# Half of an expert's first product with split rows as the stationary operand, in a fused attention and expert kernel

**Profiler page.** One profiled execution on the slowest core, in us unless ns is written; L12 is line 12 of the kernel. 1 busy time (PEld: TensorE's weight loads), 2 busy tenths in 40 slices (PEclk: granted clock), 3 DMA queues, 4 the chain that ended last, 5 costly groups with the idle time before them and its releaser, 6 DMA issues.

```text
span 654.3 us, 11181 instructions
## 1 busy us (share of the span) xinstructions
PE 634.8 (97%) x3479; PEld 564.5 (86%) x3479; DVE 387.4 (59%) x728; ACT 371.4 (57%) x574; POOL 368.2 (56%) x259
## 2 busy tenths in 40 slices
PE   8799999999999999999999999999999989999996
PEld 7689999999999989788888888888878878999995
DVE  6677777686867776443335777337776354654452
ACT  3466777777777779544445665446656352434440
POOL 2467898898989874265555444554444643222321
PEclk9899999999999999999999999999999989999999
DMA  7767788795959653254354544464445566999700
GB/s 166 149 131 160 164 190 171 159 196 138 231 128 221 144 140 90 56 161 128 112 141 149 160 128 160 128 224 130 145 132 173 159 248 221 403 401 347 252 31 25
DMA packets 97981, 111.17 MB, mean 170 GB/s; under 512 B 36867, under 2 KB 63715, under 8 KB 97952
## 3 DMA queue, kind: packets, MB, share of 16 engines
q1 hardware_dynamic: 95390, 105.94, 58.3%
q10 hardware_dynamic: 962, 1.78, 1.3%
q0 software_dynamic: 1600, 3.10, 1.2%
HBM read 76.57 MB, written 13.45 MB: 138 GB/s over the span
## 4 chain that ended last, share of the span: by engine, by line
PE 56%; issue 20%; POOL 12%; DVE 4%; DMA 3%; ACT 2%; SPq 1%; POOLq 1%; DVEq 0%; ACTq 0%
PE value_ps L693 12%; PE bank L891 9%; POOL wo_lo L1565 7%; PE bank L903 7%; PE work_ps L654 5%; PE bank L763 5%; PE score_ps L672 4%; POOL wi_lo L1561 4%; PE score_ps L675 4%; DVE half_max L1217 2%; DMA q_lm<-shift_rows 1%; PE work_ps L639 1%; PE bank L772 1%; PE bank L774 1%; PE bank L773 1%
## 5 line engine op out<-in xcount | busy, mean ns | idle before, releaser
L1532 POOL TENSOR_TENSOR probs_lo<-probs,probs_hi 128x772 fp32r<-128x772 f32 x84 | 159.5, 1902 | 39.3 <-ACT probs L989 39.2
L1565 POOL TENSOR_TENSOR wo_lo<-raw_rows,wo_hi 128x512 fp32r<-128x512 f32 x48 | 62.0, 1293 | 91.2 <-ACT wo_hi L1057 91.2
L1217 DVE TENSOR_REDUCE half_max<-work_ps 128x1 f32<-128x384 f32 x184 | 98.5, 553 | 23.7 <-PE work_ps L654 18.6
L987 ACT ACTIVATE probs_hi<-score_ps 128x768 fp32r<-128x768 f32 x96 | 78.4, 816 | 54.2 <-PE score_ps L675 53.5
L1561 POOL TENSOR_TENSOR wi_lo<-raw_rows,wi_hi 128x512 fp32r<-128x512 f32 x48 | 70.5, 1469 | 42.4 <-ACT wi_hi L1010 40.2
L1311 DVE TENSOR_TENSOR gf<-bank,sig 128x512 f32<-128x512 f32 x48 | 33.2, 691 | 100.8 <-ACT sig L1069 100.7
L1069 ACT ACTIVATE sig<-bank 128x512 f32<-128x512 f32 x48 | 28.7, 598 | 105.7 <-PE bank L763 105.6
L989 ACT ACTIVATE probs<-score_ps 128x768 f32<-128x768 f32 x96 | 77.8, 811 | 0.0
L772 PE MATMUL bank<-wo_hi,g_hi 128*128 128x512 f32 x188 | 73.1, 389 | 0.0
L773 PE MATMUL bank<-wo_lo,g_hi 128*128 128x512 f32 x188 | 73.1, 389 | 0.0
L774 PE MATMUL bank<-wo_hi,g_lo 128*128 128x512 f32 x188 | 73.1, 389 | 0.0
(11 more groups left out here) (178 smaller groups left out, 1290.3 us busy)
## 6 DMA issues: line engine op xcount, KB each, us to landing
w_raw<-in_moe_w SPq DMA_DIRECT2D x8, 2048.0 KB, 11.2
raw_rows<-in_moe_w_in SPq DMA_DIRECT2D x48, 256.0 KB, 2.8
raw_rows<-in_moe_w_out SPq DMA_DIRECT2D x48, 256.0 KB, 2.7
w_raw<-in_moe_w SPq DMA_DIRECT2D x16, 512.0 KB, 3.5
w_more<-in_moe_w SPq DMA_DIRECT2D x4, 2048.0 KB, 10.6
q_hh<-hi_rows SPq DMA_DIRECT2D x30, 192.0 KB, 3.6
expert_rows<-pad_rows SPq DMA_DIRECT2D x19, 257.0 KB, 4.5
raw_q<-in_q SPq DMA_DIRECT2D x16, 192.0 KB, 4.2
```

The source lines that it names most:

```text
L987: act.activation(probs_hi[s % RING][:, :, 0:HALF], score_ps[s % 2][:, :, 0:HALF], ACT.Exp, scale=float(D) ** -0.5)
L1217: dve.tensor_reduce(half_max[a][:, x, h:h + 1], ps, AX.X, ALU.max).then_inc(work_free, 1)
L1532: pool.tensor_tensor(probs_lo[s % RING][:], probs[s % 2][:], probs_hi[s % RING][:].bitcast(F32), ALU.subtract).then_inc(probs_ready, 1)
L1565: pool.tensor_tensor(wo_lo[:, s, :], raw_out[:, s, :], wo_hi[:, s, :].bitcast(F32), ALU.subtract).then_inc(wo_ready, 1)
```

**Starting point.**

- median of 3 runs: 657.51 us (656.73 to 658.26)
- the profiled execution: 656.23 us, of which the profiled span is 654.3 us
- busy share of the span: PE 97%, DVE 59%, ACT 57%, POOL 56%
- mean granted TensorE clock: 0.992 of full speed

**Reference program.**

```python
def _moe2_ref(x, w_skip, w_gate, w1, w2):
    do_compute = x @ w_skip > 0
    out = x.copy()
    xc = x[do_compute]
    e_idx = np.argmax(xc @ w_gate, axis=1)
    gate_w = ...                                # softmax weight of the chosen expert
    for e in range(E):
        mask = e_idx == e
        h = np.maximum(xc[mask] @ w1[e], 0.0)   # first product, 512 -> 1024
        y[mask] = gate_w[mask, None] * (h @ w2[e])   # second product, 1024 -> 512
    out[do_compute] = xc + y
```

**Change tried.** Expert 0 is made as before. For experts 1 to 7 the hidden values 0 to 511 come from `first_rows_product`: the turned rows, split into x_hi and x_lo (fp32r), are stationary, the lower halves of w1, split into w1_hi and w1_low, move (12 matmuls of 512 columns in place of 16 fp32 matmuls of 128). The result has rows on the partitions; ScalarE copies it out of PSUM, and TensorE turns it with four transposes in the middle of the upper half, which stays in fp32. w1_low is written over the raw weights. ScalarE gets two copies for w1_hi, one for x_hi and one for the hidden rows; VectorE two subtractions for w1_low and one for x_lo, put between the relu steps. The output buffer has two places instead of four, and the loops over the experts on TensorE and ScalarE are unrolled.

```diff
+            def first_rows_product(b, s):
+                k_ = 0
+                low = w1_low[b][:, :, 0:F2 // 2]
+                for x, w in ((x_hi, w1_hi), (x_hi, low), (x_lo, w1_hi)):
+                    for d in range(DT):
+                        last = pe.matmul(moe_ps[s][:], x[:, d * P:(d + 1) * P], w[:, d, :], start=(k_ == 0), stop=(k_ == 3 * DT - 1))
+                        k_ += 1
+                last.then_inc(rows_done, 1)
+
+            def turn_hidden(n, s):
+                pe.wait_ge(h_rows_ready, n)
+                for j in range(FT2 // 2):
+                    last = pe.transpose(ht_ps[s][0][:, j * P:(j + 1) * P], h_rows[:, j * P:(j + 1) * P], ident)
+                last.then_inc(first_done, 1)
...
-                for last in first_product(b, xst[:, s, :], ht_ps[s]):
+                if n == 0:
+                    for last in first_product(b, xst[:, s, :], ht_ps[s]):
+                        last.then_inc(first_done, 1)
+                else:
+                    pe.wait_ge(x_lo_ready, n)
+                    pe.wait_ge(w1_lo_ready, 2 * n)
+                    pe.wait_ge(moe_free, n + 1)
+                    first_rows_product(b, s)
+                    for f in range(FT2 // 2, FT2):
+                        if f == 3 * FT2 // 4:
+                            turn_hidden(n, s)
+                        for d in range(DT):
+                            last = pe.matmul(ht_ps[s][1][:, f % 4 * P:(f % 4 + 1) * P], w1_of[b][:, d, f * P:(f + 1) * P],
+                                             xst[:, s, d * P:(d + 1) * P], start=(d == 0), stop=(d == DT - 1))
                     last.then_inc(first_done, 1)
...
-            with pe.Fori(0, E // XB) as i:
-                for b in range(XB):
-                    expert(XB * i + b, i, b)
+            for n in range(E):
+                expert(n, n // XB, n % XB)
...
             def turned_rows(n, s):
                 act.wait_ge(xst_full, n + 1)
                 act.copy(xst[:, s, :], xst_ps[s][:]).then_inc(xst_ready, 1)
+                if n:
+                    act.copy(x_hi[:], xst_ps[s][:]).then_inc(x_hi_ready, 1)
+
+            def high_first(n, k):
+                if k == 0:
+                    act.wait_ge(w1_in[n % XB], 16 * (n // XB) + 16)
+                    if n > 1:
+                        act.wait_ge(rows_done, n - 1)
+                dims = slice(k * DT // 2, (k + 1) * DT // 2)
+                act.copy(w1_hi[:, dims, :], w1_of[n % XB][:, dims, 0:F2 // 2]).then_inc(w1_hi_ready, 1)
+
+            def hidden_rows(n, s):
+                act.wait_ge(rows_done, n)
+                act.copy(h_rows, moe_ps[s][:]).then_inc(h_rows_ready, 1)
...
+                if n:
+                    hidden_rows(n, s)
                 for h in (0, 1):
+                    if more:
+                        high_first(n + 1, h)
                     high_hidden(n, s, h)
...
-            with act.Fori(0, E // 2 - 1) as i:
...
+            for n in range(E):
+                expert(n, n // 2, n % 2, more=n + 1 < E)
...
+            def low_first(n, k):
+                dims = slice(k * DT // 2, (k + 1) * DT // 2)
+                dve.wait_ge(w1_hi_ready, 2 * (n - 1) + k + 1)
+                dve.tensor_tensor(w1_low[n % XB][:, dims, 0:F2 // 2], w1_of[n % XB][:, dims, 0:F2 // 2],
+                                  w1_hi[:, dims, :].bitcast(F32), ALU.subtract).then_inc(w1_lo_ready, 1)
+
+            def low_rows_of(n):
+                dve.wait_ge(xst_ready, n + 3)
+                dve.wait_ge(x_hi_ready, n)
+                dve.tensor_tensor(x_lo[:], xst[:, n % 2, :], x_hi[:].bitcast(F32), ALU.subtract).then_inc(x_lo_ready, 1)
+
             def finish(b):
-                return dve.scalar_tensor_tensor(res[:, b, :], moe_ps[b % 2][:], xs[:, b, DM:DM + 1], xs[:, b, 0:DM],
+                return dve.scalar_tensor_tensor(res[:, b % 2, :], moe_ps[b % 2][:], xs[:, b, DM:DM + 1], xs[:, b, 0:DM],
                                                 ALU.mult, ALU.add)
...
                 for h in (0, 1):
+                    if n + 1 < E:
+                        low_first(n + 1, h)
                     low_hidden(n, s, h)
                 if n + 1 < E:
+                    low_rows_of(n + 1)
                     for k in range(1, PIECES - 1):
                         low_second(n + 1, 1 - s, k)
                 dve.wait_ge(second_done, PIECES * n + PIECES)
-                if n >= XB:
-                    dve.wait_ge(res_out[b], 16 * (n // XB))
+                if n >= 2:
+                    dve.wait_ge(res_out[(n - 2) % XB], 16 * ((n - 2) // XB + 1))
```

More of the change, by code:

```diff
@@ L222, in build @@
         features_memory.close()
+        with ExitStack() as low:
+            w1_low_more = sb("w1_low_more", [P, XB - 2, DT, F2], F32R, low)
         w1_more = sb("w1_more", [P, XB - 2, DT, F2])
@@ L227, in build @@
         ht_hi, ht_lo = sb("ht_hi", [P, F2], F32R), sb("ht_lo", [P, F2], F32R)
-        ht_x = sb("ht_x", [P, F2])
-        sb("rest_of_dense_memory", [P, 2 * DT * N + (16 + TT) * CH - (2 * FT2 * DM + (XB - 2) * DT * F2 + 2 * DM + 3 * F2)])
+        w1_hi = sb("w1_hi", [P, DT, F2 // 2], F32R)
+        x_hi, x_lo = sb("x_hi", [P, DM], F32R), sb("x_lo", [P, DM], F32R)
+        with ExitStack() as low:
+            w1_low_raw = sb("w1_low_raw", [P, 2, DT, F2], F32R, low)
         w1_raw = sb("w1_raw", [P, 2, DT, F2])
@@ L233, in build @@
         w1_of = [w1_raw[:, 0], w1_raw[:, 1]] + [w1_more[:, b] for b in range(XB - 2)]
+        w1_low = [w1_low_raw[:, 0], w1_low_raw[:, 1]] + [w1_low_more[:, b] for b in range(XB - 2)]
+        ht_x = w1_more[:, 0, 0, :]
         y = sb("y", [P, NT, ROW])
         xs = sb("xs", [P, XB, ROW])
-        res = raw_rows[:].rearrange("p a b d -> p (a b) d")
+        res = raw_rows[:, 0]
+        h_rows = raw_rows[:, 1, 0, :]
         r8 = lambda name, dt=F32: sb(name, [P, NT, E], dt)
@@ L264, in build @@
         xst_ps, ht_ps, moe_ps = bank[0:2], [bank[2:4], bank[4:6]], bank[6:8]
-        chosen = ht_x[:, 0:TT * P].rearrange("p (t s) -> p t s", s=P)
+        chosen = h_rows.rearrange("p (t s) -> p t s", s=P)
         early_rows = xs[:, XB - 1, :]
@@ L315, in build @@
         xst_full, xst_ready, first_done = sem("xst_full"), sem("xst_ready"), sem("first_done")
+        w1_hi_ready, w1_lo_ready, x_hi_ready, x_lo_ready = (
+            sem("w1_hi_ready"), sem("w1_lo_ready"), sem("x_hi_ready"), sem("x_lo_ready"))
+        rows_done, h_rows_ready = sem("rows_done"), sem("h_rows_ready")
         w2_hi_ready, low_dve, low_pool = sem("w2_hi_ready"), sem("low_dve"), sem("low_pool")
@@ L1614, in scatter @@
                 return pool.indirect_dma_start(
-                    out, bass.IndirectOffsetOnAxis(xs[:, b, DM + 1:DM + 2].bitcast(U32), 0), res[:, b, :], None,
+                    out, bass.IndirectOffsetOnAxis(xs[:, b, DM + 1:DM + 2].bitcast(U32), 0), res[:, b % 2, :], None,
                     bounds_check=N - 1, oob_is_err=False)
```

**Effect.** Run time stayed within half a per cent, down by 0.48%.

The change made the kernel faster: 653.93 us in place of 657.88 us (medians of six runs each), a ratio of 0.9952 with a 95% interval of 0.9935 to 0.9969, or 3.2 us (2.0 to 4.3 us). A ratio here is estimated from the single runs of both kernels and is not the quotient of the two medians; these lie 3.95 us apart, which is inside that interval. The forecast was 655.0 us and a range of 653.9 to 656.8 us.

The account below looks back on a forecast made before the run. TensorE, never resting in the experts, was taken as the bound: 3.57 us removed against 2.75 and 0.44 added saves 0.38 us an expert, 2.7 for seven, less 0.2 gives 2.5 us, so 655.0 us, range 653.9 to 656.8.

Parts of the forecast that it names:

- The sum: TensorE per expert: 3.57 us removed, 2.75 and 0.44 us added, saving 0.38 us; 2.7 us for seven, 2.5 after allowance.
- the term taken off: In the experts' total saving: 0.2 us deducted for changes of operand and small waits, leaving 2.5 us.
- The added work beside the path: In each expert: some 3.3 us more on ScalarE and 3.8 us on VectorE, both ending near 10 of 12.7 us.
- The thinnest margin: Ahead of the second product: first relu's low part ready at 6.7 us, wanted at 7.2, half a microsecond.
- the strongest way to a slower kernel: Weight subtraction ahead of first relu's low part: 1 us later, TensorE waits some 0.5 us, 658.4 us; slower chance 0.11.

**Why the prediction was right.**

The main cause of the outcome is that TensorE, which alone sets the pace in the experts, needs less time for half of a first product. Sixteen fp32 matmuls with 128 moving columns took 3.57 us; twelve fp32r matmuls with 512 columns and four transposes take 2.72 + 0.44 = 3.16 us. With some 0.03 us from the second product an expert's period (from the start of its first product to that of the next expert's) fell from 13.07 to 12.62 us, and seven experts give 3.15 us. That is what the stretch of the experts, from the first matmul of expert 0 to the start of VectorE's last step on the output, lost in the traces (104.83 to 101.69 us), and the timed runs agree with it (ratio 0.9952, or 3.2 us, with 2.0 to 4.3 us in the interval).

- **What bounds the kernel there.** The forecast said that TensorE never rests in the experts, so that every microsecond taken from it comes off the end. Right: the chain through experts 1 to 7 holds pieces of TensorE alone, and with four more matmuls left out of each of them the stretch fell by another 6.34 us, the full time of those 28 matmuls, and the kernel took 647.97 us.
- **The sum.** It had 2.75 us for the twelve matmuls (2.72 measured), 0.44 us for the transposes (0.44) and 3.57 us for what goes, 0.38 us an expert and 2.7 us for seven, and took 0.2 us off for changes of operand type and small waits. The gain of the experts was 3.15 us and not 2.5. Of the 0.65 us that were missing, 0.2 us are the term taken off, for which the traces show nothing, and the rest is the period, which fell by 0.45 us: the twelve matmuls and the second product were each some 0.03 us shorter per expert than reckoned. The second product went from 5.49 to 5.46 us with the new first product only: it stayed at 5.49 us with the loops unrolled alone, and with all the split work beside the old first product. Why, no run here shows.
- **The range.** The mechanism was right and the gain reckoned a fifth too small; that the median came out inside the range is partly luck: 653.93 us lies 0.03 us above its lower end, and three of the six runs lie below it. Single runs of the kernel after spread from 653.36 to 656.53 us, as much as the whole gain.
- **The added work beside the path.** The forecast reckoned 3.3 us more on ScalarE and 3.8 us on VectorE and held that none of it would delay TensorE. Right: measured are 3.0 and 3.1 us more (the subtractions for the weights took 1.23 us, where the forecast allowed up to 1.6), and TensorE waits for none of it. With all that work done while TensorE kept its old fp32 product, the kernel took 658.26 us against 657.95 us (ratio 1.0003, 0.9987 to 1.0018), with the old period of 13.07 us.
- **The thinnest margin.** The forecast put it ahead of the first relu's low part, at half a microsecond. Right: it is 0.6 us. It also named this step as the strongest way to a slower kernel: 1 us later there would cost TensorE some 0.5 us an expert. That price holds. With one more piece of the split weights (1.2 us on VectorE, 1 us on ScalarE) ahead of that step it ended 1.0 us later in an expert, the second product began 0.5 us later, in every expert from 0 to 6 it waited, and the kernel took 658.95 us against 657.95 us before (ratio 1.0007, 0.9991 to 1.0024). So where the pieces stand decides over the whole gain, though VectorE and ScalarE have a quarter of the stretch free.
- **A part not priced.** Unrolling the loops came with the change. Alone it took 657.58 us against 657.95 us, a ratio of 0.9988 (0.9974 to 1.0001), and 104.81 us for the experts in place of 104.83, so none of the experts' gain is its doing.

The price of fp32 agrees with the Trainium skill, "FP8 and Floating Point Precision", section TensorE Precision Notes, by which a true fp32 product takes four passes through the array: an fp32 matmul of 128 columns took 7.14/32 = 0.223 us here, an fp32r one of four times the columns 0.2265 us, so the two cost nearly the same. An estimate from "TensorE: Matmul & The Clock Gate" of the Trainium skill, section "Wait — 56ns, not 53.3ns?", which gives 55.6 ns from start to start for matmuls of 128 columns and 215.7 ns for 512 at the full clock, is 0.222 us for four passes of 128 columns, as here, and 2.59 us for the twelve fp32r matmuls, where the trace has 2.72 us; the trace decides.

**What to carry to other kernels.**

Where one engine has no gap, price a change by that engine's spacing between instructions, not by their durations in the groups: the 512-column matmuls are listed with 0.39 us each and follow each other every 0.227 us. Here an fp32 product with 16 narrow matmuls was beaten by one of 12 wide fp32r matmuls plus four transposes, but only by 0.41 us of 3.57, because the transposes took back half of what the product saved. Work added to engines with free time is free as long as what stands ahead of the step that the busy engine needs next still ends in time: here one piece of 1.2 us ahead of the relu step left 0.6 us, and a second one cost 0.5 us an expert. Find the margin of that step in the timeline, and put behind the step whatever is longer than it.

**What the runs showed of the hardware.**

- A short wait of TensorE costs more than the idle time shown for it: in the kernel with both pieces of the split weights ahead of the relu steps 0.27 us of idle came with 0.24 us more for the second product in the chain (5.70 us for 5.46), because a matmul lasts 0.47 us when it stands first and adds only 0.23 us when it overlaps the one before it.
- Executions of the same code differ by as much as the whole gain here: 29 runs of the kernel before spread from 654.98 to 660.63 us. In the six traces, whose attention is the same code, TensorE's waits for the shift rows' transfers in the first 130 us summed to between 0.8 and 3.6 us, and its mean granted clock from 30 to 60 us was between 0.93 and 1.00. A comparison of the changed stretch in two traces (104.83 and 101.69 us) is sharper than that of two spans (654.3 and 654.6 us).
- VectorE's first subtraction for the w2 of each of experts 1 to 7 took some 2.2 us and the other two 1.2 us each, in the kernel before and in the kernel after; each time the slow one began while GpSimd was still making its own quarter (in the kernel after one runs from 597.25 us for 2.22 us, GpSimd's from 595.99 us for 2.40 us). That GpSimd is the cause was not tested. The slow one lifts the mean of the group to 1.6 us, which is no price for a piece that stands elsewhere.
